# Layer two of a fused attention and MLP kernel: all block products of a step first, then all down pieces

### What is the reference?

```python
x = attention(q, k, v)                    # q, k, v: 4 batches, 8 heads, 576 rows, 64 columns
h = x @ w_in                              # layer one
x = (s * maximum(h, 0)**2 + b) @ w_out
h = x @ w_in2                             # layer two
g = h * tanh(log1p(exp(minimum(h, 20))))  # mish; h > 20: h * tanh(h)
out = g @ w_out2
```

### What does the change do?

In layer two (steps 16 to 39) TensorE runs the seven products in the order P1, P5, P6, P3, P7, P2, P4 and then all down pieces of the step ahead. ScalarE takes P1, P5, P6 and P7 first and the rest of its work after, VectorE its three sums first, both keep the copies of finished output pieces (`take_z`) for late in the step, and the six stores of a finished block are issued after the loads of w_out. `sum12` has one more wait, on `G_ready`.

```diff
--- before.py
+++ after.py
@@ -578,15 +578,12 @@
                     load_k(late_unit(n + 2))
                 if late_unit(n + 1):
                     load_v(late_unit(n + 1))
-                if leave:
-                    for piece in range(3):
-                        store(k - 1, piece)
                 if n + 2 < NSTEP:
                     load_W(n + 2)
                 if 1 <= n < NSTEP - 1:
                     load_O(n + 1)
                 if leave:
-                    for piece in range(3, 6):
+                    for piece in range(6):
                         store(k - 1, piece)
             sp.wait_ge(stored, 16 * (N // P))
 
@@ -905,38 +902,34 @@
                 k, j = divmod(n, NJ)
                 leave = j == 0
                 turning = n == 2 * NJ
-                take_p(n, "P1")
+                for name in ("P1", "P5", "P6", "P7"):
+                    take_p(n, name)
                 if turning:
                     finish_layer_one(n - 1)
-                if n - 1 == 2 * NJ:
-                    take_z(1, 4)
-                take_p(n, "P5")
-                take_p(n, "P6")
-                if turning:
-                    stage_turn(k - 1)
                 if n + 1 < NSTEP:
                     W_high(n + 1, 0)
                     W_high(n + 1, 1)
-                if leave and not turning:
-                    take_z(k - 1, 0)
+                mish(n, "C21")
                 mish(n, "C12")
+                if turning:
+                    stage_turn(k - 1)
                 G_high(n, "C12")
-                take_p(n, "P7")
-                if leave:
-                    take_z(k - 1, 2)
-                O_high(n)
                 mish(n, "C22")
                 G_high(n, "C22")
-                if turning:
-                    take_z(k - 1, 0)
-                mish(n, "C21")
                 mish(n, "C11")
                 G_high(n, "C21")
                 G_high(n, "C11")
+                O_high(n)
                 if leave and not turning:
-                    take_z(k - 1, 4)
+                    take_z(k - 1, 0)
+                if leave:
+                    take_z(k - 1, 2)
                 for name in x_at(n, 1):
                     X_high(k + 1, name)
+                if turning:
+                    take_z(k - 1, 0)
+                if leave:
+                    take_z(k - 1, 4)
 
             for n in range(2 * NJ):
                 step_of_layer_one(n)
@@ -1193,6 +1186,8 @@
 
             def sum12(n):
                 dve.wait_ge(bank_b_done, 3 * n + 2)
+                if n:
+                    dve.wait_ge(G_ready, 4 * n if n > 2 * NJ else 4 * n - 1)
                 dve.wait_ge(bank_a_taken, 4 * n + 2)
                 nc.vector.tensor_tensor(h_half(n, "C12"), bank_b(n), c_part(n, 1), ALU.add).then_inc(c12_done, 1)
 
@@ -1268,27 +1263,24 @@
             def step_of_layer_two(n):
                 k, j = divmod(n, NJ)
                 leave = j == 0
+                sum12(n)
+                sum22(n)
+                sum11(n)
                 if n == 2 * NJ:
                     G_lower(n - 1, "C21")
                     next_operands(n - 1)
-                sum12(n)
                 if n + 1 < NSTEP:
                     W_lower(n + 1, 0)
                     W_lower(n + 1, 1)
+                for name in ("C12", "C22", "C21", "C11"):
+                    G_lower(n, name)
+                O_lower(n)
                 if leave:
                     take_z(k - 1, 1)
-                G_lower(n, "C12")
-                sum22(n)
-                O_lower(n)
-                sum11(n)
-                G_lower(n, "C22")
-                if leave:
                     take_z(k - 1, 3)
-                G_lower(n, "C21")
-                G_lower(n, "C11")
+                next_operands(n)
                 if leave and len(order(k - 1)) > 5:
                     take_z(k - 1, 5)
-                next_operands(n)
 
             for n in range(2 * NJ):
                 step_of_layer_one(n)
@@ -1563,7 +1555,7 @@
             kv_product(late_unit(0))
             product(0, "P4")
             product(0, "P2")
-            for n in range(1, NSTEP):
+            for n in range(1, 2 * NJ):
                 product(n, "P1")
                 down(n - 1, 0)
                 if late_unit(n - 1):
@@ -1582,14 +1574,21 @@
                 down(n - 1, 2)
                 product(n, "P7")
                 down(n - 1, 3)
-                if n in (NJ, 2 * NJ):
-                    turn(n // NJ - 1)
+                if n == NJ:
+                    turn(0)
                 if late_unit(n):
                     kv_product(late_unit(n))
                 product(n, "P2")
                 product(n, "P4")
                 for q in range(4, len(order((n - 1) // NJ))):
                     down(n - 1, q)
+            for n in range(2 * NJ, NSTEP):
+                for name in ("P1", "P5", "P6", "P3", "P7", "P2", "P4"):
+                    product(n, name)
+                for q in range(len(order((n - 1) // NJ))):
+                    down(n - 1, q)
+                    if n == 2 * NJ and q == 3:
+                        turn(1)
             for q in range(len(order(NB - 1))):
                 down(NSTEP - 1, q)
```

### What does the profiler show before the change?

One profiled execution on the slowest core, in us unless ns is written; L12 is line 12 of the kernel. 1 busy time (PEld: TensorE's weight loads), 2 busy tenths in 40 slices (PEclk: granted clock), 3 DMA queues, 4 the chain that ended last, 5 costly groups with the idle time before them and its releaser, 6 DMA issues.

```text
span 824.9 us, 11608 instructions
## 1 busy us (share of the span) xinstructions
PE 814.6 (99%) x4394; PEld 707.5 (86%) x4394; DVE 537.4 (65%) x805; ACT 479.2 (58%) x826; POOL 163.4 (20%) x187
## 2 busy tenths in 40 slices
PE   7999999999999999999999999999999999999998
PEld 5788887888888888888889988988989899899896
DVE  6887667767886688878886456545556645435433
ACT  6654433344576677877777566556466556555543
POOL 5100000020222122313232212311312311211200
PEclk9999999999999999999999999999999999999999
DMA  9922531210234131323222212213312212412212
GB/s 261 341 58 54 114 75 42 67 44 26 64 79 111 52 103 54 101 64 90 66 89 67 87 52 77 78 52 105 125 52 65 90 52 89 135 59 65 71 45 76
DMA packets 110808, 69.97 MB, mean 85 GB/s; under 512 B 47776, under 2 KB 96928, under 8 KB 110752
## 3 DMA queue, kind: packets, MB, share of 16 engines
q1 hardware_dynamic: 109792, 68.11, 28.5%
q10 hardware_dynamic: 960, 1.11, 0.5%
HBM read 64.49 MB, written 4.72 MB: 84 GB/s over the span
## 4 chain that ended last, share of the span: by engine, by line
PE 92%; DVE 4%; ACT 2%; DMA 1%; issue 1%; SPq 0%; POOL 0%; DVEq 0%
PE banks L1445 32%; PE banks L1487 27%; PE banks L1491 10%; PE banks L1387 10%; PE banks L1405 9%; PE banks L1370 2%; PE banks L1328 1%; DMA q_raw<-in_q_dram 1%; PE banks L1351 1%; DVE qmax L1009 0%; ACT W_hi L719 0%; DVE qsum L1035 0%; DVE W L1079 0%; DMA qbuf<-in_q_dram 0%; ACT hbuf L836 0%
## 5 line engine op out<-in xcount | busy, mean ns | idle before, releaser
L1487 PE MATMUL banks<-O_hi,G 128*128 128x512 f32 x640 | 220.8, 393 | 0.5 <-DVE G L1218 0.3
L1445 PE MATMUL banks<-X_hi,W_hi 128*128 128x384 f32 (+1 forms) x560 | 184.0, 329 | 0.3 <-ACT hbuf L832 0.2
L1445 PE MATMUL banks<-X_hi,W 128*128 128x384 f32 (+1 forms) x560 | 181.8, 325 | 0.0
L1487 PEld LDWEIGHTS banks<-O_hi,G 128*128 128x128 f32 x640 | 120.1, 188 | 22.6 <-issue 1.0
L1487 PE MATMUL banks<-O,G 128*128 128x512 f32 x320 | 126.2, 394 | 0.0
L1218 DVE TENSOR_TENSOR G<-hbuf,G 128x384 fp32r<-128x384 f32 (+1 forms) x160 | 93.3, 596 | 41.8 <-ACT G L846 40.4
L1197 DVE TENSOR_TENSOR hbuf<-banks,cbuf 128x384 f32<-128x384 f32 (+1 forms) x40 | 21.1, 529 | 146.3 <-PE banks L1445 145.8
L1445 PEld LDWEIGHTS banks<-X_hi,W_hi 128*128 128x128 f32 x560 | 105.2, 188 | 11.5 <-issue 2.7
L636 POOL TENSOR_TENSOR W_raw<-W_raw 128x256 f32<-128x256 f32 x40 | 39.6, 989 | 372.3 <-DMA W_raw<-in_moe_w_in_dram 365.2
L1445 PEld LDWEIGHTS banks<-X_hi,W 128*128 128x128 f32 x560 | 105.1, 188 | 0.0
L1445 PE MATMUL banks<-T,W_hi 128*128 128x384 f32 (+1 forms) x320 | 104.0, 325 | 0.0
(11 more groups left out here) (127 smaller groups left out, 1320.7 us busy)
## 6 DMA issues: line engine op xcount, KB each, us to landing
W_raw<-in_moe_w_in_dram SPq DMA_DIRECT2D x160, 128.0 KB, 2.2
O_raw<-in_moe_w_out_dram SPq DMA_DIRECT2D x40, 512.0 KB, 3.4
out_dram<-xy SPq DMA_DIRECT2D x18, 256.0 KB, 3.0
kbuf<-in_k_dram SPq DMA_DIRECT2D x24, 144.0 KB, 3.0
g_flat<-in_v_dram SPq DMA_DIRECT2D x24, 144.0 KB, 3.2
win_raw<-in_moe_w_in_dram SPq DMA_DIRECT2D x3, 1024.0 KB, 11.7
wout_raw<-in_moe_w_out_dram SPq DMA_DIRECT2D x3, 1024.0 KB, 13.3
g_flat<-in_v_dram SPq DMA_DIRECT2D x4, 288.0 KB, 9.8
```

What stands on the lines that cost most here:

```text
L1445: last = nc.tensor.matmul(bank_a(n) if on_a else bank_b(n), w[:, i, :], x[:, i, :], start=(name in ("P1", "P5", "P2") and i == 0 and m == ...
L1487: last = nc.tensor.matmul(Z[i], g2[:, f, a, cols], w[:, f, :], start=(j == 0 and f == 0 and m == 0), stop=(j == NJ - 1 and f == 1 and m == ...
```

### How long did it take before?

| | |
|---|---|
| median of 3 runs | 826.81 us |
| profiled execution, its time | 826.68 us |
| profiled execution, its span | 824.9 us |
| TensorE matmul busy | 814.6 us (99%) |
| TensorE weight load busy | 707.5 us (86%) |
| VectorE busy | 537.4 us (65%) |
| ScalarE busy | 479.2 us (58%) |
| GpSimd busy | 163.4 us (20%) |
| TensorE's share of the chain that ended last | 92% |

### What happened to the run time?

The kernel needs nearly the same time, 0.42% less.

The kernel after takes 823.37 us (median of 6 runs, 823.17 to 824.17); the kernel before, run beside it, 827.06 us (826.4 to 827.85). The medians are 3.7 us apart; the ratio is 0.9958 with a 95% interval of 0.9948 to 0.9969, which is 3.5 us, between 2.6 and 4.3. The profiled execution has a span of 822.4 us, against 824.9.

A forecast was written before the change was run, and what follows sets the result against it. The prediction took TensorE to bound layer two, with all matmuls kept and only reordered. It set the gain at zero and expected the copies to fit, giving 827.2 us, range 825.6 to 833.0.

The forecast's parts named there:

- TensorE bounds layer two: Layer two, 60 us from 500 us: TensorE busy all 60.00 us at full clock, VectorE 33.88, ScalarE 34.70.
- At the change from product to down piece nothing is added: TensorE in layer two, starts at 600.99, 601.16, 601.39: no added time at the change, so reordering gains zero.
- a step of about 15.4 us: TensorE in layer two: 42 matmuls at 0.17 us and 36 at 0.23 per step; 24 steps about 370 us.
- Full busy time: TensorE in layer two: busy 60.00 of 60 us, so no gap worth speaking of to win back; gain zero.
- The copies between the block products still fit: Handoffs between layer two's products: copy 0.87 us, sum 0.93, behind six matmuls of 1.04; 0.17 and 0.11 us left.
- ScalarE's and VectorE's other work may go behind: Layer two: weights, mish, G's parts fit in 8.3 us of down pieces; G and O wanted only after seven products.
- the risk of the handoffs: Way back to TensorE 0.06 us late on 5 handoffs in 24 steps: adds 7 us, 834 us; slower had 0.32.

### Why was the prediction wrong?

The prediction said 827.2 us, in a range of 825.6 to 833.0, most likely no change; the kernel took 823.37, 2.2 us below the range and faster than the kernel before by 3.5 us (ratio 0.9958, 0.9948 to 0.9969).

**TensorE bounds layer two: right.** In every stretch of layer two it is busy all the time at the full clock, before and after, and the time follows the length of its step.

**"At the change from product to down piece nothing is added", so there is no gain in reordering: this step failed, and it is the main cause of the outcome.** When TensorE goes from 384-column to 512-column matmuls, the starts behind the change come late: 229, 234, 235, 225, 230, 236 ns instead of the settled 226.7, and at the way back up to 185 instead of 173.3. Each such pair loses 33 ns after six down matmuls and 67 ns after twelve or more. The kernel before made five such pairs per step and lost 0.20 us, the kernel after makes one and loses 0.067. A step went from 15.640 to 15.507 us; 24 of them give 3.2 us, and 3.15 were measured from the start of layer two to the last matmul. Two experiments show it. With TensorE given back five or three alternations a step, the other engines left in their new orders and only w_out's high and low parts made earlier so that nothing waits in the steps, the step was 15.640 us again and the kernel took 827.6 and 827.8 us, beside 827.0 before. And with all matmuls of a step cut to 384 columns, the old and the new order had the same step, 13.52 us, with every start 173 ns after the last.

The trace before could have told this. The cost was looked for between the last matmul of one kind and the first of the other, in two intervals read to 10 ns; it lies in up to nine intervals behind, a few ns in each. The prediction added up a step of about 15.4 us and did not set it against the measured step, 15.64. Its intervals, 0.17 and 0.23, are rounded by up to 5 ns each, 0.39 us over 78 of them, so that sum alone could not have settled it; the settled ones, 173.3 and 226.7 ns, give 15.44. What is left is 0.2 us a step, nearly 5 us in 24 steps, with TensorE shown as fully busy and no wait inside the steps.

**Full busy time was taken as proof that nothing could be won.** In 240 us of layer two TensorE was busy 240.00 us before and after, while the matmuls in it rose from 1200 to 1214 and the weight loads' busy time from 216.10 to 218.20 us. The Trainium skill ("Perfetto Trace Analysis", Identifying the Most-Contended Engine) says that matmul busy time is a poor measure of TensorE's distance from its limit and that the busy share of weight loads is a better one. This case's traces agree: the first stayed at 100%, the second went from 90.0% to 90.9%.

**The copies between the block products still fit: right.** The prediction allowed 0.87 us for ScalarE's copy and 0.93 for VectorE's sum, inside the 1.04 us of one product, and saw a risk of 7 us if the way back to TensorE took longer than what was left. They fit in every step. Timeline of the kernel after, where P6 waits for ScalarE's copy of P1:

```profile
609.95 0.34 PE L1437 MATMUL banks<-X_hi,W 128*128 128x384 f32 x1
610.13 0.33 PE L1437 MATMUL banks<-X_hi,W_hi 128*128 128x384 f32 x1
...
610.33 0.49 ACT L814 ACTIVATE cbuf<-banks 128x384 f32<-128x384 f32 x1 [3.17 <-PE banks L1437]
...
611.00 0.33 PE L1437 MATMUL banks<-X_hi,W 128*128 128x384 f32 x1
611.00 0.19 PEld L1437 LDWEIGHTS banks<-X_hi,W_hi 128*128 128x128 f32 x1
611.17 0.33 PE L1437 MATMUL banks<-X_hi,W_hi 128*128 128x384 f32 x1
```

P1's last matmul starts at 609.95, the copy ends at 610.82, P6's first weight load starts 0.18 us later, and P6 begins at 611.17, on the beat 0.17 us behind P5's last. ScalarE had been free for 3.17 us before it.

**ScalarE's and VectorE's other work may go behind: right for this order only.** The new orders give TensorE nothing to wait for because all seven products come first. With five alternations on TensorE and the new orders on the others, VectorE's low part of w_out came too late for the first down piece, TensorE waited 1.9 us a step, a step took 17.9 or 19.4 us and the kernel 896.1.

**The chances.** No change got 0.60, and at 0.4% the outcome is no change where one is counted from 2% on. But slower got 0.32 and faster 0.08, because the only effect priced was the risk of the handoffs, and that effect did not occur. The effect that decided had no price at all: that the time stayed near the forecast is due to its size and not to the reasoning.

### What carries over to other kernels?

Where one engine is fully busy, set the sum of its settled intervals against the measured step before saying that nothing can be won; what is left over has a place in the timeline. On TensorE, keep matmuls of one width together: here each change between 384 and 512 columns and back cost 33 to 67 ns, in lateness spread over up to nine starts behind each change; three changes a step with longer rows cost as much as five with short ones, and only one was cheap. A reordering of the helper engines belongs to one order of TensorE: without it, theirs cost 69 us here, twenty times what the pair gains.

### What was not expected of the hardware?

- The lateness behind a change of width is the same to about 1 ns in every step, whichever product or down piece it stands behind. Without the change (all 384 columns) it is absent. What inside TensorE makes it was not tested: nothing here tells a queue of weight loads from the array itself.
- Settled starts are 226.7 ns apart at 512 columns, 173.3 at 384 and 146.7 at the 320 of layer one. At 2.4 GHz the columns alone are 213.3, 160.0 and 133.3, so each matmul with its weight load has 13.3 ns on top. The Trainium skill ("TensorE: Matmul & The Clock Gate", Wait — 56ns, not 53.3ns?) gives N / 2.4 GHz plus about 2.5 ns from start to start for back-to-back matmuls, N being the columns; here the form holds and the constant, 13.3, does not.
- A wait of TensorE of 1.9 us a step cost more than itself. With five alternations and the late w_out the waits sum to 42.1 us, but the kernel was 69 us slower than before. The granted clock of a 60 us stretch was 0.94 to 0.97; in about every second step some ten matmuls behind the wait started 427 or 320 ns apart, the 1.2 GHz level, and that step took 19.4 us instead of 17.9.
- In layer two (500 to 740 us) VectorE's low part of G went from 604 to 835 ns in the mean and GpSimd's first weight sum from 799 to 1314 ns (durations on GpSimd are rough in the profile), with the same work. The new order puts them side by side in time: VectorE's low part of w_out took 1.23 us in a step before, just ahead of GpSimd's sums, and 1.76 us in a step after, in the middle of them; in the kernels with w_out's parts made earlier it took 1.21 again. That they hinder each other was not tested alone. Neither is on the path.
